# Four column tiles in one PSUM bank for the sign-bit projections of an attention head

## What was changed

The four bits fills of a head become four matmuls with a stationary operand of 32 columns, whose results stand in partitions 0 to 31, 32 to 63, 64 to 95 and 96 to 127 of one bank. The projection isn't split, and the product is in float32. All four are issued together, behind the wait for the drain of all four transposes. The bits take 32 partitions of `k_bits` and `q_bits` in place of 64, the scores' second product contracts over 96 rows in place of 128, and the constants of 32 and 128 partitions are made on POOL. The splitting of the projection at the start is gone.

```diff
+    DB = D + Q                                # D = 64, Q = 32
-        bit_proj = att(P)
+        bit_proj = att(Q)

         def prep_bank(h, i):
             if isinstance(h, int) and h == 0:
-                return quads[i % 4]
-            return quads[i if i < 4 else 1 + (i - 4) % 3]
+                return quads[i if i < 4 else 1]
+            return quads[i if i < 4 else 1]
+
+        def bits_side(i):
+            return slice(Q * (i - 4), Q * (i - 3))

 # scalar engine, drain_work
-                    dst = (k_bits if kind == "k_bits" else q_bits)[p][D:P, cols]
-                    nc.scalar.activation(dst, bank[D:P, 0:HALF], ACT.Sign, scale=-LIFT if kind == "q_bits" else LIFT,
-                                         bias=below[D:P, :]).then_inc(s_work_free, 1)
+                    dst, side = (k_bits if kind == "k_bits" else q_bits)[p][D:DB, cols], bits_side(i)
+                    nc.scalar.activation(dst, bank[side, 0:HALF], ACT.Sign, scale=-LIFT if kind == "q_bits" else LIFT,
+                                         bias=below[side, :]).then_inc(s_work_free, 1)

 # tensor engine
-                elif kind == "k_bits":
-                    nc.tensor.matmul(bank[:, 0:HALF], proj_high[:, :], k_parts[p][:, cols], start=True, stop=False)
-                    last = nc.tensor.matmul(bank[:, 0:HALF], low_of_k[:, :], k_parts[p][:, cols],
-                                            start=False, stop=True)
-                elif kind == "q_bits":
...
-            def bits_of_head(h, p, first, last):
-
-                for i in range(first, last):
-                    fill_work(h, i, p, PREP * h + i - 2)
+            def bits_of_head(h, p):
+
+                pe.wait_ge(s_work_free, PREP * h + 4)
+                bank = prep_bank(h, 4)
+                for i in range(4, PREP):
+                    parts, half = k_parts[p] if i < 6 else q_parts[p], i % 2
+                    nc.tensor.matmul(bank[bits_side(i), 0:HALF], bit_proj, parts[:, half * HALF:(half + 1) * HALF].bitcast(f32),
+                                     start=True, stop=True).then_inc(s_work_full, 1)

-                    done = nc.tensor.matmul(tile_ps[c % 2][:, cols], q_bits[p][:, tile], k_bits[p][:, cols],
+                    done = nc.tensor.matmul(tile_ps[c % 2][:, cols], q_bits[p][0:DB, tile], k_bits[p][0:DB, cols],
                                             start=False, stop=True)
...
                             if not last:
-                                bits_of_head(h + 2, p, 4, PREP - 1)
-                        if t == 5 and not last:
-                            bits_of_head(h + 2, p, PREP - 1, PREP)
+                                bits_of_head(h + 2, p)

 # gpsimd engine
-            split_proj()
             finish_first_bits()
```

More of the change, by code:

```diff
@@ L130, in routed_layers @@
                 k_bits = [att_sb(f"k_bits{i}", [P, S]) for i in range(2)]
[L131 to L134, removed]
             area = early.enter_context(nc.sbuf_tensor("area", [P, AREA], f32))
@@ L238, in routed_layers @@
         s_const = sem("consts_ready")
-        s_zeros = sem("zeros_ready")
         s_step_c = sem("const_step")
@@ L248, in routed_layers @@
         s_bit_step = sem("bits_step")
-        s_halves = sem("halves_ready")
+        s_below = sem("below_ready")
         s_first_bits = sem("first_bits_drained")
@@ L259, in routed_layers @@
         s_work_free = sem("work_free")
-        s_proj_step = sem("proj_split_step")
         s_bits = sem("k_bits_ready")
@@ L356, in routed_layers @@
         PREP = len(PREP_KINDS)
-        FIRST_NEEDS = [0, 0, 0, 0, 2, 2, 4, 4]
         def prep_bank(h, i):
             if isinstance(h, int) and h == 0:
-                return quads[i % 4]
-            return quads[i if i < 4 else 1 + (i - 4) % 3]
+                return quads[i if i < 4 else 1]
+            return quads[i if i < 4 else 1]
+        def bits_side(i):
+            return slice(Q * (i - 4), Q * (i - 3))
         def k_drained(h):
@@ L508, in _ @@
             for r0 in (0, D):
-                twice = bit_proj[r0:r0 + D, D:P].rearrange("d (r c) -> d r c", r=2)[:, :, 0:BITS]
+                twice = bit_proj[r0:r0 + D, :].rearrange("d (r c) -> d r c", r=2)[:, :, 0:BITS]
                 act.dma_start(twice, proj_twice).then_inc(s_proj, 16)
@@ L550, in _ @@
                     drain_work(1, 2 * t + half, 1)
-            act.wait_ge(s_halves, 5)
+            act.wait_ge(s_below, 1)
             def first_batch_row_out(c):
@@ L680, in _, with two_valued @@
             pool.sem_inc(s_logits, 1)
-            for shift, upper, lower in ((q_shift, 0.0, -1.0), (k_shift, BIG, 0.0)):
+            def two_valued(shift, upper, lower):
                 step(nc.gpsimd.memset(shift[:, :], upper))
-                step(nc.gpsimd.memset(shift[D + 32:P, :], lower))
+                step(nc.gpsimd.affine_select(out=shift[:, :], in_=shift[:, :], compare_op=ALU.is_ge, fill=lower,
+                                             base=D + Q // 2 - 1, pattern=[[0, 1]], channel_multiplier=-1))
+            two_valued(k_shift, BIG, 0.0)
+            two_valued(q_shift, 0.0, -1.0)
+            step(nc.gpsimd.memset(q_shift[DB:P, :], 0.0))
+            step(nc.gpsimd.affine_select(out=q_shift[:, :], in_=q_shift[:, :], compare_op=ALU.is_ge, fill=-1.0,
+                                         base=DB + Q // 2 - 1, pattern=[[0, 1]], channel_multiplier=-1))
             pool.sem_inc(s_const, 1)
+            two_valued(k_half, 0.5 * BIG, -0.5 * BIG)
+            two_valued(q_half, 0.5, -0.5)
             def more_constants():
@@ L712, in hold @@
                 pool.sem_inc(s_pool_held, 1)
[L714 to L722, removed]
             def split_rows(h, p, loads):
@@ L740, in finish_first_bits @@
                 hold(s_first_bits, 2)
-                nc.gpsimd.tensor_scalar(k_bits[0][D:P, :], k_bits[0][D:P, :].bitcast(f32), -BIG, k_shift[D:P, :],
+                nc.gpsimd.tensor_scalar(k_bits[0][D:DB, :], k_bits[0][D:DB, :].bitcast(f32), -BIG, k_shift[D:DB, :],
                                         ALU.mult, ALU.add).then_inc(s_bit_step, 1)
@@ L749, in finish_bits @@
                 hold(s_bit_step, 2 * h + 1)
-                ks, qs = k_bits[p][D:P, :], q_bits[p][D:P, :]
+                ks, qs = k_bits[p][D:DB, :], q_bits[p][D:DB, :]
                 hold(s_work_free, drained + 2)
-                nc.gpsimd.tensor_scalar(ks, ks.bitcast(f32), -0.5 * BIG, k_half[D:P, :], ALU.mult, ALU.add).then_inc(s_bit_step, 1)
+                nc.gpsimd.tensor_scalar(ks, ks.bitcast(f32), -0.5 * BIG, k_half[D:DB, :], ALU.mult, ALU.add).then_inc(s_bit_step, 1)
                 hold(s_bit_step, 2 * h + 2)
                 hold(s_work_free, drained + 4)
-                nc.gpsimd.tensor_scalar(qs, qs.bitcast(f32), 0.5, q_half[D:P, :], ALU.mult, ALU.add).then_inc(s_bits, 1)
+                nc.gpsimd.tensor_scalar(qs, qs.bitcast(f32), 0.5, q_half[D:DB, :], ALU.mult, ALU.add).then_inc(s_bits, 1)
                 hold(s_bits, h + 1)
@@ L779, in _ @@
             split_rows(2, 0, 1)
-            hold(s_halves, 5)
             finish_bits(1, 1, k_drained(1) + 2)
@@ L834, in first_bits @@
             def first_bits(kind, half, w, bank):
-                cols = slice(half * HALF, (half + 1) * HALF)
+                cols, side = slice(half * HALF, (half + 1) * HALF), bits_side(w)
                 dve.wait_ge(s_work_full, w + 1)
                 if kind == "k_bits":
-                    nc.vector.tensor_scalar(k_bits[0][D:P, cols], bank[D:P, 0:HALF], 0.0, None,
+                    nc.vector.tensor_scalar(k_bits[0][D:DB, cols], bank[side, 0:HALF], 0.0, None,
                                             ALU.is_gt).then_inc(s_first_bits, 1)
                 else:
-                    nc.vector.tensor_scalar(q_bits[0][D:P, cols], bank[D:P, 0:HALF], 0.0, q_shift[D:P, :],
+                    nc.vector.tensor_scalar(q_bits[0][D:DB, cols], bank[side, 0:HALF], 0.0, q_shift[side, :],
                                             ALU.is_lt, ALU.add).then_inc(s_first_bits, 1)
@@ L931, in _ @@
             nc.vector.memset(ones[:, :], 1.0).then_inc(s_ones, 1)
[L932 to L937, removed]
+            nc.vector.memset(below[:, :], -0.5 * LIFT * 2.0 ** -126).then_inc(s_below, 1)
             for i, (nat, raw, high) in enumerate(((k_nat[0], slice(0, D), slice(D, P)), (q_nat[0], slice(D, P), slice(0, D)))):
@@ L1205, in fill_work @@
                     pe.wait_ge(s_turned, copied)
[L1206 to L1215, removed]
-                elif kind == "k_bits":
-                    nc.tensor.matmul(bank[:, 0:HALF], proj_high[:, :], k_parts[p][:, cols], start=True, stop=False)
-                    last = nc.tensor.matmul(bank[:, 0:HALF], low_of_k[:, :], k_parts[p][:, cols],
-                                            start=False, stop=True)
-                elif kind == "q_bits":
-                    nc.tensor.matmul(bank[:, 0:HALF], proj_high[:, :], q_parts[p][:, cols], start=True, stop=False)
```

(17 more changed lines are left out.)

## The program it belongs to

```python
scale = 1.0 / np.sqrt(D)
n_bits = proj.shape[1]                         # 6; proj is (64, 6)
q_bits = (np.einsum('bhsd,dk->bhsk', q, proj) > 0).astype(np.int64)
k_bits = (np.einsum('bhsd,dk->bhsk', k, proj) > 0).astype(np.int64)
powers = 2 ** np.arange(n_bits)
q_bucket = np.sum(q_bits * powers, axis=-1)
k_bucket = np.sum(k_bits * powers, axis=-1)
mask = q_bucket[:, :, :, None] == k_bucket[:, :, None, :]
scores = scale * np.matmul(q, k.transpose(0, 1, 3, 2))
scores = np.where(mask, scores, -1000000000.0)
# softmax over the keys, times v; then _moe_ref (top token per expert), then _moe2_ref
```

## The kernel as it stood

| | |
|---|---|
| median of 3 runs | 750.64 us |
| the profiled execution, its own time | 750.93 us |
| its span in the profile | 749.2 us |
| PE busy | 729.4 us (97%) |
| DVE busy | 467.6 us (62%) |
| ACT busy | 262.9 us (35%) |
| POOL busy | 155.5 us (21%) |
| one head in mid-attention, 87.70 to 100.85 us | PE busy 13.15, DVE 11.48, ACT 10.38, POOL 5.96 of 13.15 us |

### Profiler output for the unedited kernel

One profiled execution on the slowest core, in us unless ns is written; L12 is line 12 of the kernel. 1 busy time (PEld: TensorE's weight loads), 2 busy tenths in 40 slices (PEclk: granted clock), 3 DMA queues, 4 the chain that ended last, 5 costly groups with the idle time before them and its releaser, 6 DMA issues.

```text
span 749.2 us, 19355 instructions
## 1 busy us (share of the span) xinstructions
PE 729.4 (97%) x7785; PEld 635.2 (85%) x7793; DVE 467.6 (62%) x1088; ACT 262.9 (35%) x546; POOL 155.5 (21%) x192
## 2 busy tenths in 40 slices
PE   8999999999998999999999999999999999999996
PEld 5888888888875699999999999888887888788885
DVE  5888988888899887878779423632334333343331
ACT  5887878778751121221221123210122101311011
POOL 5545575466530101101101110000002000100002
PEclk9999999999999999999999999999999999999998
DMA  7375646546330644445446477200001000000001
GB/s 155 76 171 126 154 115 164 133 118 165 89 94 2 210 170 143 151 164 194 141 127 239 142 255 266 71 1 0 1 1 56 0 0 0 28 28 0 0 0 56
DMA packets 59106, 75.07 MB, mean 100 GB/s; under 512 B 28752, under 2 KB 43088, under 8 KB 58160
## 3 DMA queue, kind: packets, MB, share of 16 engines
q1 hardware_dynamic: 56560, 67.15, 30.5%
q0 software_dynamic: 2208, 7.21, 3.0%
q10 hardware_dynamic: 288, 0.01, 0.0%
HBM read 64.92 MB, written 6.29 MB: 95 GB/s over the span
## 4 chain that ended last, share of the span: by engine, by line
PE 91%; DVE 4%; issue 2%; POOL 1%; ACT 1%; DMA 1%; DVEq 0%; POOLq 0%; ACTq 0%
PE quad_ps L1560 18%; PE quad_ps L1448 11%; PE quad_ps L1460 11%; PE quad_ps L1274 9%; PE score_ps L1543 9%; PE quad_ps L1543 8%; PE quad_ps L1215 3%; PE side_ps L1385 3%; PE score_ps L1257 2%; PE side_ps L1257 2%; PE quad_ps L1243 2%; PE score_ps L1258 2%; PE side_ps L1258 2%; PE quad_ps L1283 2%; PE quad_ps L1217 1%
## 5 line engine op out<-in xcount | busy, mean ns | idle before, releaser
L1560 PE MATMUL quad_ps<-y_s,w_in_s 128*128 128x512 f32 x576 | 137.8, 390 | 2.7 <-DVE y_s L1164 2.0
L1560 PEld LDWEIGHTS quad_ps<-y_s,w_in_s 128*128 128x128 f32 x576 | 107.9, 188 | 26.1 <-DVE y_s L1164 2.8
L1182 DVE TENSOR_TENSOR gate<-quad_ps,sig 128x512 f32<-128x512 f32 x48 | 33.2, 692 | 146.3 <-ACT sig L660 146.3
L534 ACT ACTIVATE att_area<-att_area 128x768 f32<-128x768 f32 x96 | 89.9, 937 | 44.3 <-DVE att_area L873 43.9
L660 ACT ACTIVATE sig<-quad_ps 128x512 f32<-128x512 f32 x48 | 28.7, 598 | 210.5 <-PE quad_ps L1560 210.5
L1448 PE MATMUL quad_ps<-area,experts_w 128*128 128x192 f32 x512 | 97.6, 338 | 2.0 <-ACT area L620 1.6
L1460 PE MATMUL quad_ps<-area,experts_w 128*128 128x192 f32 x512 | 87.2, 328 | 0.0
L1448 PEld LDWEIGHTS quad_ps<-area,experts_w 128*128 128x128 f32 x512 | 83.1, 192 | 2.7 <-ACT area L620 2.7
L1460 PEld LDWEIGHTS quad_ps<-area,experts_w 128*128 128x128 f32 x512 | 82.9, 190 | 0.0
L1543 PE MATMUL score_ps<-w_out_s,gate_s 128*128 128x512 f32 x288 | 72.6, 389 | 0.0
L1543 PE MATMUL quad_ps<-w_out_s,gate_s 128*128 128x512 f32 x288 | 72.6, 389 | 0.0
(11 more groups left out here) (180 smaller groups left out, 1151.6 us busy)
## 6 DMA issues: line engine op xcount, KB each, us to landing
experts_w<-in_moe_w SPq DMA_DIRECT2D x15, 2048.0 KB, 8.4
att_area<-in_v SPq DMA_DIRECT2D x64, 192.0 KB, 3.8
experts_w<-in_moe_w_in SPq DMA_DIRECT2D x8, 512.0 KB, 5.4
w_out_raw<-in_moe_w_out SPq DMA_DIRECT2D x4, 1024.0 KB, 8.7
experts_w<-in_k SPq DMA_DIRECT2D x16, 192.0 KB, 3.7
experts_w<-in_q SPq DMA_DIRECT2D x16, 192.0 KB, 3.6
k_bits<-k_parts SPq DMA_DIRECT2D x16, 192.0 KB, 3.5
x_rows<-att_area SPq DMA_DIRECT2D x8, 384.0 KB, 3.0
```

What stands on the lines that cost most here:

```text
L534: nc.scalar.activation(probs[c % 3], probs[c % 3], ACT.Exp, scale=-1.0, bias=neg_max[:, c:c + 1], accum_out=row_sum[:, c:c + 1]).then_inc( ...
L1182: nc.vector.tensor_tensor(gate[:, :], layer_ps[f % 2][:, 0:GT], sig[:, :], ALU.mult).then_inc(s_mul, 1)
L1560: done = nc.tensor.matmul(layer_ps[f % 2][:, 0:GT], w_in_s[:, a, w_cols], y_s[:, c, b, :], start=(c == 0 and a + b == 0), stop=(c == DC - ...
```

## Forecast, written ahead of the run

PE was taken as the bound in mid-attention, busy for all of a head's 13.15 us. Terms: +2.8 us for 14 heads and +0.4 us at the start, so 750.6 + 3.2 = 753.8 us, range 748.5 to 761.0.

## Timing with the edit

Run time went up by 0.89%.

| | before | after |
|---|---|---|
| median | 750.68 us (4 runs, 749.43 to 751.03) | 756.50 us (4 runs, 755.62 to 758.13) |
| ratio after / before | | 1.0089, 95% interval 1.0076 to 1.0102 |
| the profiled execution, its own time | 750.93 us | 756.28 us |
| its span | 749.2 us | 754.5 us |
| PE busy | 729.4 us | 721.2 us |

A forecast was written before the change was run, and what follows sets the result against it.

The forecast's parts named there:

- PE is lighter by about 0.4 us a head: Bits fills on PE: eight float32r products, about 1.4 us, give way to four float32 ones, 1.0 us; 0.4 us less.
- four float32 tiles run beside each other: Bits fills on PE: four small tiles run together, 0.64 us plus about 0.35 us for going in and out.
- The rival in which the tiles run two by two: Bits fills on PE: tiles share the operand stream in twos, fills last 1.3 us, time near 762 us; no separate chance.
- This gain doesn't arrive: Each head ahead of `weighted`: later drains start it about 0.2 us later, PE idle; +2.8 us for 14 heads.
- The fills let the first drain begin 1.0 us after the point where they began before: Fills before ACT's drains: 0.17 (entry) + 0.64 + 0.17 (pipeline) = 1.0 us before any fill is complete.
- Four drains at 0.53 us: ACT's bit drains in each head: four in a row at 0.53 us, to 94.76, `weighted` starting at about 94.85.
- At the start 0.4 us: Program start, head 0: fills wait for the last transposed drain and complete 0.4 us later; +0.4 us.
- The rest of the kernel unchanged: Outside prepared heads and start: the sum has no further term; the rest of the start's chain is called unchanged.
- The way to the other side: Fills and ACT drains: fills complete by 0.7 us, drains faster, PE keeps 0.2 us a head, 747.8 us; faster overall 0.20.

## Afterwards

### Why the direction was right and the size half of what was measured

The forecast was 753.8 us, 3.2 more than before; measured were 756.5, 5.8 more. The cause of the loss: in the changed kernel the last of four bit drains on ACT releases the multiplication with v on PE, and it ends 0.8 us after PE has run out of other work. PE waits for it 13 times, 10.7 us in all. With one drain over 128 partitions in place of the four the wait is gone, and the kernel takes 744.0 us where the changed one takes 756.5 and the one before 750.7.

- PE is lighter by about 0.4 us a head, and four float32 tiles run beside each other: right. PE busy fell from 729.4 to 721.2 us, and with the drains out of the way a head takes 12.70 us against 13.17. The forecast took 160 ns for a record of 192 columns, which no line of before shows as such; in the changed kernel a tile's second record of 384 columns starts 0.35 us after its first, where the forecast had 0.32. The rival in which the tiles run two by two and the time is near 762 us didn't come about: all four matmuls take 0.78 us up to the next scores.
- This gain doesn't arrive, since the drains come later and nothing had slack there: right.
- The fills let the first drain begin 1.0 us after the point where they began before: right. That point is 1.25 us behind the start of the products ahead of them, 94.69 us in the head shown after, and the first drain begins at 95.71, 1.02 us on.
- Four drains at 0.53 us, 2.12 us: this is the term that was mis-sized. They took 2.37 us from 95.71 to 98.08, and with the fills' 1.02 and 0.05 us to PE that makes 3.44 us where the kernel before had 3.01: 0.43 us a head, not 0.2. Over the 13 heads that wait (the forecast counted 14) it is 5.5 us, not 2.8. The 0.53 us is half the length of a pair in the trace of before (1.05 us), which is no spacing: in that pair and the drain behind it, two starts lie 0.94 us apart, 0.47 each, and one drain lasts 0.57. Drains overlapped by 0.10 us before. Read rightly, four would have made 3 x 0.47 + 0.57 = 1.98 us, and a head would have come out even with before (1.02 + 1.98 + 0.05 = 3.05 against 3.01 us), the whole program at about 751.5 us. So the direction was in part luck: a misread spacing happened to lie nearer to what the changed kernel does. What wasn't foreseen is that the overlap ends: in the changed kernel the drains read partitions 0, 32, 64 and 96 in turn and start 0.60 us apart. With three of them on the same partitions (and the fills cut to 96 columns, in both kernels compared) the spacing of these fell back to 0.47 us and a head from 13.14 to 12.85 us; with the tiles spread over three banks it stayed 0.60 us and the time at 756.8. Against the kernel before, whose four drains had a gap ahead of the last and ran for 2.32 us in all, 0.38 of the 0.43 us is the later start of the first drain and 0.05 the longer run.
- At the start 0.4 us: too small as well. The first multiplication with v begins 1.3 us later in the profiled run. The first fills came 0.68 us later, 0.30 of it ahead of anything that the forecast spoke of (the first transposes began at 5.71 in place of 5.41), and 0.26 of it is the wait for the q drains: with the k fills waiting for the k drains alone, the first fills began 2.05 us after the first transposes in place of 2.31. From the first fill to DVE's first drain it took 0.10 us more. The run from DVE's first drain to the first scores grew by 0.19 us, and another 0.35 us went behind the first scores. What moved the first transposes isn't settled: they vary by 1 us (5.7 to 6.7) between the traces of kernels with the change, and the forecast's sum had nothing on them.
- The rest of the kernel unchanged: right for the work. The later stages of the profiled run took 1.5 us less than before, in a trace whose granted clock was 1.00 in the stretch of routing behind the attention where that of before had 0.89. Two kernels with the small tiles that had 0.89 there took as long for these stages as before (549.2 and 549.3 us against 549.2). So the 6.8 us lost up to there show as 5.3 us in the spans; the medians differ by 5.8 us.
- The way to the other side, faster drains and the fills done in 0.7 us: it didn't happen by itself, but a gain was there to be had. It needed fewer drains, not faster ones.

### What to carry to other kernels

Packing several small products into one bank pays when they are also drained together: here one drain (744.0 us) or two (746.1) saved time against the 750.7 of before, three (751.4) and four (756.5) did not. A drain over 128 partitions cost what one over 32 did, and the price of packing was four of those in a row between PE's fills and the next use of the bank. Before a change takes work from the busy engine, look for the wait behind that work which ends just in time in the profile: if its release isn't made earlier, the gain turns into idle time. In a run of instructions on one engine take the distance from start to start, not the length of a group divided by its count.

### What the runs showed of the hardware

Drains of 384 columns from PSUM, 0.57 us long, start 0.47 us apart on ACT when the next reads the same partitions as the last, and about 0.60 us when it reads others. The 0.60 us was the same with one bank and with three, and whether they wrote the partitions that they read (two and three drains) or always 64 to 95 (four drains); the 0.47 us was seen with the drains in different banks alone, reading partitions 64 on or 0 to 31 and writing 64 on. DVE's first drains behave alike: a pair took 1.03 us before, 1.13 with partitions 0 and 32, and 1.03 and 1.01 us where both were at 64 or both at 0. Why it is so no run here shows.

A Sign over 128 x 384 took 0.58 us and over 32 x 384 0.57 us. The Trainium skill ("TensorEngine Tiling (Array Packing)", PSUM Bottleneck) warns that after the speed-up the copy out of PSUM may become the bottleneck, and advises to vectorize the access over tiles in the same bank. Both are borne out here: 756.5 us with four drains, 744.0 us with one.
